# Issue order of the opening loads: first-batch x tiles ahead of the last weight pieces and the tables

### Which function is being tuned?

```
X = np.fft.fft(x, axis=1); X = np.fft.fft(X, axis=2); t = X.real      # x: (2, 3008, 256)
h = t.reshape(6016, 256) @ w_in1                                      # 256 -> 2048
g = np.maximum(h, 0) + alpha * np.minimum(h, 0)
y = g @ w_out1                                                        # 2048 -> 256
h = y @ w_in2;  g = h * (1 / (1 + np.exp(-h)))
out = g @ w_out2
```

### Which lines change?

The order of the sync engine's opening loads changes; no transfer is added, removed or resized. x tile 1 goes ahead of w_in1 piece 2, x tile 2 ahead of w_in1 piece 3 and of all tables, the small turn table ahead of w_in1 piece 1. x tile 3, the first of the second batch, goes behind the three sine tables (188.5, 188.5 and 178.2 KB).

```diff
             load_w(0)
             sp.dma_start(dm[:, 1], dmat[:, 1]).then_inc(dm_in[1], 16)
             load_x(0)
+            sp.dma_start(turn_sb[:, :, :], turn).then_inc(turn_in, 16)
             load_w(1)
-            sp.dma_start(turn_sb[:, :, :], turn).then_inc(turn_in, 16)
+            load_x(1)
             load_w(2)
-            load_x(1)
+            load_x(2)
             load_w(3)
             load_trig(0)
-            load_x(2)
             load_trig(1)
             load_trig(2)
-            load_x(3)
             for j in range(ST):
                 sp.dma_start(trig_sb[0:rows(j), j, SIN_2], trig[j, 0:rows(j), SIN_2]).then_inc(sin_in[j], 16)
+            load_x(3)
             load_x(4)
             load_x(5)
```

### What does the profiler show before the change?

The page is one execution under the profiler, slowest core; times in us unless marked ns, Lnnn a source line. Parts: engine busy times, 40 slices in busy tenths (PEclk is TensorE's granted clock), DMA queues, the critical chain, the costliest instruction groups (busy, mean ns, idle before and its releaser), DMA issues.

```text
span 988.6 us, 12128 instructions
## 1 busy us (share of the span) xinstructions
PE 970.8 (98%) x4172; PEld 784.6 (79%) x4172; DVE 592.0 (60%) x957; ACT 428.6 (43%) x713; POOL 333.1 (34%) x300
## 2 busy tenths in 40 slices
PE   7799999999999999999999999999999999999998
PEld 3458888888888888888888888888888888888886
DVE  5889988644468844458844358854348854444343
ACT  3458777622246632237642227642217642222221
POOL 4759898700027710017720006730006740000000
PEclk9999999999999999999999999999999999999999
DMA  9663220000010000010000001000001000001001
GB/s 283 180 200 103 64 79 1 11 0 1 1 63 2 10 1 0 0 40 23 0 10 0 0 0 62 0 10 0 0 0 42 0 0 1 1 1 43 1 1 42
DMA packets 17847, 31.46 MB, mean 32 GB/s; under 512 B 3760, under 2 KB 13865, under 8 KB 17062
## 3 DMA queue, kind: packets, MB, share of 16 engines
q1 hardware_dynamic: 17816, 31.07, 10.1%
HBM read 21.79 MB, written 9.26 MB: 31 GB/s over the span
## 4 chain that ended last, share of the span: by engine, by line
PE 92%; DVE 0%; issue 0%
PE PS L415 31%; PE PS L414 31%; PE PS L416 31%; DVE stage L765 0%; DVE a_sb L779 0%
## 5 line engine op out<-in xcount | busy, mean ns | idle before, releaser
L871 POOL TENSOR_TENSOR g_lo<-h,g_hi 128x502 fp32r<-128x502 f32 x192 | 241.0, 1277 | 447.1 <-ACT g_hi L610 447.1
L415 PE MATMUL PS<-g_hi,wo_lo 128*128 128x502 f32 x768 | 299.6, 390 | 0.0
L414 PE MATMUL PS<-g_lo,wo_hi 128*128 128x502 f32 x768 | 298.9, 389 | 0.5 <-ACT uv_out L543 0.5
L416 PE MATMUL PS<-g_hi,wo_hi 128*128 128x502 f32 x768 | 298.9, 389 | 0.0
L617 ACT ACTIVATE h<-PS 128x502 f32<-128x502 f32 x192 | 113.0, 591 | 365.3 <-PE PS L416 365.2
L803 DVE CAST g_hi<-h 128x502 fp32r<-128x502 f32 x192 | 80.4, 419 | 294.1 <-PE PS L416 294.1
L414 PEld LDWEIGHTS PS<-g_lo,wo_hi 128*128 128x128 f32 x768 | 144.2, 188 | 31.4 <-ACT uv_out L543 0.9
L415 PEld LDWEIGHTS PS<-g_hi,wo_lo 128*128 128x128 f32 x768 | 144.6, 188 | 30.4
L416 PEld LDWEIGHTS PS<-g_hi,wo_hi 128*128 128x128 f32 x768 | 144.4, 188 | 29.7
L605 ACT ACTIVATE PS<-h,slope 128x502 f32<-128x502 f32 x192 | 123.5, 675 | 86.3 <-DVE h L787 86.2
L795 DVE SCALAR_TENSOR_TENSOR h<-PS,sign,h 128x502 f32<-128x502 f32 x192 | 133.2, 736 | 23.9 <-ACT PS L605 23.9
(11 more groups left out here) (84 smaller groups left out, 729.2 us busy)
## 6 DMA issues: line engine op xcount, KB each, us to landing
out_dram<-stage SPq DMA_DIRECT2D x12, 502.0 KB, 3.3
xin<-xfold_dram SPq DMA_DIRECT2D x4, 1032.0 KB, 13.3
stage<-w_out_dram SPq DMA_DIRECT2D x16, 256.0 KB, 3.3
uv_scratch<-uv_out SPq DMA_DIRECT2D x4, 753.0 KB, 6.1
uv<-uv_scratch SPq DMA_DIRECT2D x6, 502.0 KB, 4.0
w_raw<-w_in_dram SPq DMA_DIRECT2D x8, 256.0 KB, 6.9
stage<-w_in_dram SPq DMA_DIRECT2D x8, 256.0 KB, 2.9
xin<-xfold_dram SPq DMA_DIRECT2D x2, 975.6 KB
```

The costliest lines, as they stand in the source:

```text
L414: nc.tensor.matmul(dst, a_hi, b_lo, start=first, stop=False)
L415: nc.tensor.matmul(dst, a_lo, b_hi, start=False, stop=False)
L416: last = nc.tensor.matmul(dst, a_hi, b_hi, start=False, stop=final)
L871: nc.gpsimd.tensor_tensor(g_lo[:, i, s, :], h[:, i, s, :], g_hi[:, i, s, :].bitcast(F32), ALU.subtract).then_inc(lo1_done, 1)
```

### How fast was the old version?

| | |
|---|---|
| time, median of 3 runs (lowest, highest) | 992.77 us (992.48, 993.83) |
| time of the profiled execution | 990.42 us |
| span of the profiled execution | 988.6 us |
| PE (TensorE) busy | 970.8 us, 98% |
| DVE (VectorE) busy | 592.0 us, 60% |
| PE busy tenths, first six of 40 slices | 7 7 9 9 9 9 |
| DVE busy tenths, first six slices | 5 8 8 9 9 8 |
| GB/s moved, first four slices | 283 180 200 103 |

### What did the forecast say?

The prediction took tile 3's landing, which VectorE's fold chain awaits, to set when the dense blocks begin. 992.77 + 1.8 us of delay gives 994.6; a little regained from less GpSimd overlap makes 994.5 us, range 992.4 to 996.0.

### Did it help?

Run time stayed within half a per cent, up by 0.27%.

Over 20 runs each, the changed kernel takes 994.92 us in the median (991.01 to 997.89) and the kernel before, measured beside it, 991.95 (989.39 to 994.91). The ratio is 1.0027, with a 95% interval of 1.0016 to 1.0038: slower by 2.7 us (1.6 to 3.8). The profiled execution took 994.51 us with a span of 992.7, against 990.42 and 988.6 before. The profiled execution of before lies 1.5 us under its median, so the two traces differ by 4.1 us, more than the medians do.

The account below looks back on a forecast made before the run.

Parts of the forecast that it names:

- Tile 3's arrival sets the time, not tile 2's: Opening, VectorE's fold chain: tile 2's 2.78 us of waiting mostly vanishes, but VectorE only waits longer for tile 3.
- The sine tables and tile 3 change places: Load queue in the opening: served in order, tile 3 lands at about 34.7 us, some 1.8 us later than 32.93.
- The first batch's order costs nothing: Opening loads: the same w_in1 pieces, x tiles and cosine tables stay ahead of tile 3; only the sine tables are added.
- Fold 2 ends earlier: VectorE in the opening: with tile 2 brought forward, its fold ends sooner and VectorE then waits longer for tile 3.
- The likeliest case within 0.2%: Whole kernel: 994.5 us, 0.17% above the kernel before, just inside the band of no change; chance 0.58.
- the case slower by over 0.2%: Whole kernel: the 555 KB of sine tables cost 3.1 us at 180 GB/s, giving 995.9 us; chance 0.35.

### Why was the prediction right in its direction and short in its sum?

The main cause: the first tile of the second batch (tile 3) stands behind the three sine tables in the one load queue, lands later, and VectorE's fold chain, which runs nearly without slack from tile 3 to the dense blocks, carries the delay to the end. In the traces the fold of tile 3 starts at 36.84 us instead of 32.93 and the span is 4.1 us longer. With that move made alone in the kernel before, the time rose by a factor of 1.0020 (1.0011 to 1.0029), 2.0 us of the 2.7 us (1.6 to 3.8) that the whole change costs.

- *Tile 3's arrival sets the time, not tile 2's.* Right. Tile 2 came 1.0 us sooner in the trace and VectorE's wait for it fell from 2.78 to 1.15 us. Nothing of that reached the end, since the next wait is for tile 3.
- *The sine tables and tile 3 change places: 1.8 us, taken from where the tables landed before.* Right in mechanism: with this move made alone the tables landed at about 32.7 to 33.6 us, where tile 3 had landed before, and tile 3 behind them. Near in size, partly by luck: the time rose by 2.0 us, but in that trace tile 3 landed at 36.40 and not at the forecast 34.7; tile 2, whose place had not changed, was 1.4 us late there as well, for a reason that is not shown.
- *The first batch's order costs nothing, because the bytes ahead of tile 3 stay the same.* This step failed, and it is the missing part of the sum. With tile 3 put back ahead of the tables the kernel was still slower by a factor of 1.0014 (1.0002 to 1.0025), 1.4 us (0.2 to 2.5), and tile 3, issued at 13.96 us against 13.75 in the kernel before, landed at 35.86 against 32.93. So the order of the loads ahead of it counted, and not only their bytes. A likely reason is the load of tile 2, which has 121 rows: with 128 rows for it (and for tile 5, the other tile of 121 rows) the rate between 16 and 20 us rose from 257 to 425 GB/s in the kernel before, the kernel's time fell by a factor of 0.9966 (0.9953 to 0.9979), and the first batch's new order, also with 128 rows, then took 988.30 us against 988.34. Moved forward, the slow tile has w_in1 piece 3 beside or behind it, whose packets took about 155 ns instead of 85. That this is the whole of the 1.4 us is not shown, because in the 128-row kernels VectorE's own folds cover part of any delay.
- *Fold 2 ends earlier.* Wrong, at no cost here. It ended at about 34.0 us in the changed kernel instead of 31.1, because w_in1 piece 3 arrived late, TensorE stood for 4.40 us, and ScalarE, in program order behind that piece, turned tiles 1 and 2 late. Tile 3 came later still, so this chain did not set the end. Had tile 3 landed at its old time, this would have held its fold by about 1 us, an estimate from 33.97 and 32.93; with tile 3 put back alone fold 2 ended at 32.80 us and held nothing.
- *The two parts do not add up cleanly.* 2.0 and 1.4 us make 3.4, and the whole measured 2.7; the intervals are wide enough for that.
- *The likeliest case within 0.2%, at 994.5 us.* The measured 994.92 is near it, but partly by luck, because the starting point moved: with 20 runs the kernel before is at 991.95, not the 992.77 of three runs. Relative to its own reference the change costs 0.27% (0.16 to 0.38), more than half as much again as the 0.17% foreseen, and lies by its median in the case slower by over 0.2%, which had been given a chance of 0.35 against 0.58.

A rival that the prediction did not see is that tile 3 is late because its issue was held up: the prediction left the issue near 14 us, and in the changed kernel it came at 17.75. The hold is not needed for the delay: with the move made alone tile 3 was issued at 14.22, in 0.34 us, and still landed at 36.40. Whether it adds something in the changed kernel is open, because in the run meant to separate it, with tile 3 ahead of the last sine table, the issue of tile 3 was itself held for 4.33 us.

### What carries over to other kernels?

Before a load is moved forward in a shared queue, find the next load that the same engine waits for and see what now stands ahead of that one: a wait that is shortened in front of a longer one is not a gain. Count what is in the queue in time and not only in bytes, because a load's row count can change the rate of the whole queue; here two tiles of 121 rows loaded with 7 unused rows more, and nothing reordered, made the kernel faster by about 3 us (2.8 by the medians, 3.4 by the ratio). And a load that only one engine needs can delay others through a third engine that works in program order: the late w_in1 piece held VectorE for 4.42 us through ScalarE, though tile 3 came later still.

### What did the hardware show?

- A 121-row load lowered the rate of the queue. With the 128-row form the stretch from 16 to 20 us moved 425 GB/s instead of 257, and packets of 8256 bytes took 312 ns instead of 599, with the DMA engines equally busy.
- Issuing a load held the sync engine in some of the orders: the three sine tables took 6.76 us to issue in the changed kernel and 1.33 in the kernel before, and tile 3's own issue 4.33 us where it stood before the last table, against 0.33. What sets this is not shown.
- TensorE's clock fell behind a gap. In the changed kernel it stood idle for 4.40 us before 24.64, and the granted clock from 24 to 28 us was 0.50, which is the 1.2 GHz level, against 1.00 from 16 to 20. The eight matmuls of the last w_in1 piece took 6.56 us. The line of the changed kernel's stretch, with the clock third from the end:

```profile
24.00:28.00 4.00, 3.36 (x4) 1.51 (x5) 3.66 (x5) 0.00 (x0) 0.41 (x2) 0.50 1.04 332
```

The kernel before has the same behind its own gap: a wait of 2.83 us for a table ended at 27.52, and the granted clock was 0.57 from 28 to 32 us. In the changed kernel's trace no cost of it shows at the end: the fold of tile 3 still waited 2.88 us for its load, and TensorE still waited 3.17 us for VectorE at 50.86.
